# The attention-to-dense hand-over: first weight pieces split earlier, tail steps reordered per engine

### What is the reference?

```python
# attention, per batch and head
for t in range(S):
    y[:, :, t] = q_t @ state
    state = state + beta_t * outer(k_t, v_t - state^T k_t)      # k normalised
x = attn_out as (3072, 384)
# dense block, w_in 384 x 2048, w_out 2048 x 384
h = x @ w_in
sp = np.where(h > 20.0, h, np.log1p(np.exp(np.minimum(h, 20.0))))
x = (h * np.tanh(sp)) @ w_out
# experts, E = 8, F = 1024
P = balanced(exp(x @ w_gate))       # 8 rounds of row and column sums
for e in range(E):
    out += P[:, e:e + 1] * (np.maximum(x @ w1[e], 0.0) @ w2[e])
```

### What does the change do?

`DENSE_WEIGHTS` names three merge steps of the last chunk's first round (the last but one in all; `has_front` leaves the last one out). After its step X1 ScalarE loads the activation table of the dense block; after Z5 and after res ScalarE and VectorE split weight pieces 0 and 1. In the tail, the two dense steps are named by half: at "h" TensorE does its nine matmuls, at "g" ScalarE and VectorE do their part of the activation chain (with splits 2 and 3 in it, as before). TensorE's order is B2 x4, h0, B3 0, B3 1, h1, B3 2, B3 3, B5 x2; VectorE's is B2 x4, B3 0, B3 1, g0, B3 2, B3 3, g1, B5 x2.

```diff
--- before.py
+++ after.py
@@ -27,8 +27,9 @@
 RMAX = bass.bass_isa.ReduceOp.max
 RADD = bass.bass_isa.ReduceOp.add
 MERGES = [2, 4, 8, 16, 32, 64]
-ATTENTION_TAIL = ([("B2", g) for g in range(4)] + [("dense", -1), ("dense", 0)] + [("B3", g) for g in range(4)]
-                  + [("dense", 1), ("B5", 0), ("B5", 1)])
+DENSE_WEIGHTS = {("X", 1): -3, ("Z", 5): -2, "res": -1}
+ATTENTION_TAIL = ([("B2", g) for g in range(4)] + [("h", 0), ("B3", 0), ("B3", 1), ("h", 1), ("g", 0), ("B3", 2), ("B3", 3),
+                                                   ("g", 1), ("B5", 0), ("B5", 1)])
 
 
 class Scope:
@@ -237,6 +238,8 @@
                 name, g = step if isinstance(step, tuple) else (step, 0)
                 if bank == "M":
                     merge(step, c, w)
+                    if last_chunk(c) and has_front and step in DENSE_WEIGHTS:
+                        fill(DENSE_WEIGHTS[step], "w")
                 elif name == "B1":
                     back(name, g, c, w)
                 elif name[0] == "B":
@@ -257,8 +260,8 @@
         slot(C - 1, 0)
         slot(C - 1, 1, has_front=False)
         for name, g in ATTENTION_TAIL:
-            if name == "dense":
-                fill(g)
+            if name in "hg":
+                fill(g, name)
             else:
                 back(name, g, C - 1, W - 1)
 
@@ -695,7 +698,7 @@
             sp.dma_start(stage[n % 2][:], (w_in, w_out)[t][:, i * PIECE * CH:(i + 1) * PIECE * CH]).then_inc(staged[n % 2], 16)
 
     def pool_program(pool):
-        attention.pool(pool, lambda f: None)
+        attention.pool(pool, lambda f, what: None)
         nc.gpsimd.memset(two[:], 2.0).then_inc(two_ready, 1)
 
     def act_program(act, extra):
@@ -742,14 +745,15 @@
                         act.wait_ge(down_done, tb * FC)
                     nc.scalar.copy(x_hi[:, m, bass.ds((tb - 1) * TB, TB)], y_bank[m][:]).then_inc(xhi_ready, 1)
 
-        def fill(f):
-            if f < 0:
+        def fill(f, what):
+            if f < -AHEAD:
                 nc.scalar.preload_act_table_set("natural_log_exp_and_others")
+            elif f < 0:
                 act.wait_ge(*attention.k_read)
-                for n in range(AHEAD):
-                    split(n)
-                act.wait_ge(two_ready, 1)
-            else:
+                split(f + AHEAD)
+            elif what == "g":
+                if f == 0:
+                    act.wait_ge(two_ready, 1)
                 step(0, f, True)
 
         attention.act(act, fill)
@@ -799,11 +803,10 @@
                     nc.vector.tensor_tensor(x_lo[:, m, at], y_bank[m][:], x_hi[:, m, at].bitcast(F32),
                                             ALU.subtract).then_inc(xlo_ready, 1)
 
-        def fill(f):
-            if f < 0:
-                for n in range(AHEAD):
-                    split(n)
-            else:
+        def fill(f, what):
+            if f >= -AHEAD and f < 0:
+                split(f + AHEAD)
+            elif what == "g":
                 step(0, f, True)
 
         attention.dve(dve, fill)
@@ -842,7 +845,7 @@
                         last.then_inc(y_done, 1)
                 last.then_inc(down_done, 1)
 
-        attention.pe(pe, lambda f: f >= 0 and step(0, f, True))
+        attention.pe(pe, lambda f, what: what == "h" and step(0, f, True))
         run(pe, step)
 
     def h_read(f):
```

### Where does the old version spend its time?

One profiled execution on the slowest core, in us unless ns is written; L12 is line 12 of the kernel. 1 busy time (PEld: TensorE's weight loads), 2 busy tenths in 40 slices (PEclk: granted clock), 3 DMA queues, 4 the chain that ended last, 5 costly groups with the idle time before them and its releaser, 6 DMA issues.

```text
span 2452.0 us, 37208 instructions
## 1 busy us (share of the span) xinstructions
PE 2410.2 (98%) x15256; PEld 2027.0 (83%) x15256; DVE 1292.3 (53%) x2413; ACT 873.1 (36%) x1900; POOL 423.5 (17%) x344
## 2 busy tenths in 40 slices
PE   6999999999999999999999999999999999999999
PEld 5888888788888878888888888888888888888887
DVE  5777777597777756333333333333333333333344
ACT  5777877675666631111111111111111111111111
POOL 6676676000000000000000000000000000000000
PEclk9999999899999999999999999999999999999999
DMA  1110110120000010110110101101101011011013
GB/s 63 45 45 24 45 45 30 31 61 1 0 0 0 26 34 3 51 43 9 48 43 14 46 11 49 43 9 48 43 14 47 14 43 43 9 48 43 18 30 70
DMA packets 59020, 79.05 MB, mean 32 GB/s; under 512 B 37600, under 2 KB 38368, under 8 KB 56928
## 3 DMA queue, kind: packets, MB, share of 16 engines
q1 hardware_dynamic: 54400, 63.33, 8.2%
q10 hardware_dynamic: 4464, 13.50, 1.6%
HBM read 71.81 MB, written 5.01 MB: 31 GB/s over the span
## 4 chain that ended last, share of the span: by engine, by line
PE 91%; DVE 4%; ACT 2%; POOL 1%; issue 1%; ACTq 0%; DMA 0%; DVEq 0%; SPq 0%; POOLq 0%
PE ex_y L54 45%; PE ex_h L54 44%; ACT at_Z L357 1%; DVE at_gram L442 1%; PE ex_logits L54 1%; PE ex_y L534 1%; ACT at_T L359 1%; DVE at_X L405 1%; DVE de_w_lo L762 1%; DVE de_en L777 1%; DVE de_hg L790 0%; DVE de_g_lo L770 0%; DVE de_en L775 0%; POOL at_RT L336 0%; PE ex_logits L609 0%
## 5 line engine op out<-in xcount | busy, mean ns | idle before, releaser
L1212 DVE SCALAR_TENSOR_TENSOR ex_r_lo<-ex_h,ex_r_hi 128x512 fp32r<-128x512 f32 x384 | 264.6, 689 | 929.3 <-ACT ex_r_hi L1091 928.9
L1091 ACT ACTIVATE ex_r_hi<-ex_h 128x512 fp32r<-128x512 f32 x384 | 229.9, 599 | 1284.8 <-PE ex_h L54 1284.8
L54 PE MATMUL ex_h<-x_hi,ex_w_hi 128*128 128x512 f32 x1152 | 448.7, 389 | 0.0
L54 PE MATMUL ex_h<-x_hi,ex_w_lo 128*128 128x512 f32 x1152 | 448.7, 389 | 0.0
L54 PE MATMUL ex_y<-ex_r_hi,ex_w_hi 128*128 128x512 f32 x1152 | 448.7, 389 | 0.0
L54 PE MATMUL ex_y<-ex_r_lo,ex_w_hi 128*128 128x512 f32 x1152 | 448.7, 389 | 0.0
L54 PE MATMUL ex_y<-ex_r_hi,ex_w_lo 128*128 128x512 f32 x1152 | 448.7, 389 | 0.0
L54 PE MATMUL ex_h<-x_lo,ex_w_hi 128*128 128x512 f32 x1152 | 448.7, 389 | 0.0
L1041 POOL TENSOR_TENSOR ex_w_lo<-ex_stage,ex_w_hi 128x512 fp32r<-128x512 f32 x90 | 115.8, 1287 | 1698.4 <-ACT ex_w_hi L1073 1660.2
L54 PEld LDWEIGHTS ex_h<-x_hi,ex_w_hi 128*128 128x128 f32 x1152 | 216.4, 188 | 44.9 <-issue 0.2
L54 PEld LDWEIGHTS ex_h<-x_hi,ex_w_lo 128*128 128x128 f32 x1152 | 216.4, 188 | 44.9
(11 more groups left out here) (150 smaller groups left out, 3331.2 us busy)
## 6 DMA issues: line engine op xcount, KB each, us to landing
ex_stage<-w_exp SPq DMA_DIRECT2D x15, 1536.0 KB, 6.5
ex_pb<-p_rows SPq DMA_DIRECT2D x90, 256.0 KB, 3.4
at_qT<-q_t ACTq DMA_DIRECT2D x10, 512.0 KB, 4.3
at_v_in<-v ACTq DMA_DIRECT2D x11, 384.0 KB, 3.2
at_k_in<-k ACTq DMA_DIRECT2D x10, 384.0 KB, 4.9
out<-ex_stage SPq DMA_DIRECT2D x60, 64.0 KB, 1.9
de_stage<-w_in SPq DMA_DIRECT2D x8, 384.0 KB, 3.3
de_stage<-w_out SPq DMA_DIRECT2D x8, 384.0 KB, 3.2
```

Of the source, the lines that this page charges most:

```text
L54: return nc.tensor.matmul(out, lhsT, rhs, start=start, stop=stop)
L1091: nc.scalar.activation(r[0][:, j, :], h_bank[j][:], ACT.Relu).then_inc(hi_ready, 1)
L1212: nc.vector.scalar_tensor_tensor(out=r[1][:, j, :], in0=h_bank[j][:], scalar=0.0, in1=r[0][:, j, :].bitcast(F32), op0=ALU.max, op1=ALU.sub ...
```

### What were the times without the change?

| | us |
|---|---|
| measured, median of 3 | 2454.57 (2454.04 to 2455.87) |
| the profiled execution's own time | 2453.79 |
| its span in the profile | 2452.0 |
| TensorE busy in the span | 2410.2 (98%) |
| VectorE busy | 1292.3 (53%) |
| ScalarE busy | 873.1 (36%) |
| GpSimd busy | 423.5 (17%) |

### What did the forecast say?

Bound: a chain alternating between TensorE and VectorE up to the first down product. Tail -6 us (about 2 from waits, 4 from the clock) plus 1.9 us price gives -4.1 us: 2450.5 us, range 2446.5 to 2455.0.

### Did it help?

New time over old: 0.9982, so close to no change.

The changed kernel takes 2450.1 us (median of 21 runs, 2448.22 to 2453.81) against 2454.57 us (21 runs, 2452.9 to 2457.41): a ratio of 0.9982, 95% interval 0.9976 to 0.9988. That is 4.5 us less by the medians.

The account below looks back on a forecast made before the run.

Parts of the forecast that it names:

- the two waits: Tail: TensorE's idle 1.31 us for weight splits and 1.42 us for a VectorE addition go; about 2 of 2.7 us count.
- the price: Last round but one: VectorE's 1.82 us of splits and ScalarE's 1.28 us table load, 1.9 of 3.1 us on the path.
- the clock: Tail: with both gaps closed, the second up group and the attention matmuls around it run at full clock, 4 us less.
- both slow stretches of the tail: Tail's two up groups, each about 2.2 us slow from low clock; one stretch, over the first group, was to remain.
- That the clock fell because TensorE went idle: Tail: the clock fell as TensorE went idle, averaging 0.66 over the next 10.68 us.

### Why was the prediction right, and where its terms were off?

The kernels of this study by stretch, in us, one trace each. The first stretch is the last round but one, from its first cast of T2 to that of the last round; the second goes on to the end of the last B2; the tail goes from there to the first down product. "Low" is the time at half clock over the second and third stretch, from windows of 0.1 us at the falls and rises of the clock. Each ratio is against executions of the kernel before taken beside the run, whose median was 2454.57 us for the whole change, 2454.38 us for the filled gaps and 2453.93 us for the others.

| kernel | round before last | to the last B2's end | tail | sum | low | median, and ratio |
|---|---|---|---|---|---|---|
| before | 36.55 | 34.39 | 21.83 | 92.77 | 13.6 | 2454.57 |
| before, second trace | 36.55 | 34.40 | 22.58 | 93.53 | 17.1 | 2453.2 (one run) |
| before, TensorE's gaps filled | 36.55 | 34.49 | 18.36 | 89.40 | 3.4 | 2450.34, 0.9989 |
| early load and splits alone | 39.00 | 36.55 | 17.42 | 92.97 | 10.3 | 2453.61, 1.0001 |
| new order alone | 36.57 | 35.88 | 15.96 | 88.41 | 10.2 | 2448.89, 0.9983 |
| whole change | 39.02 | 36.12 | 13.20 | 88.34 | 6.8 | 2450.1, 0.9982 |
| whole change, prepared in the last round | 36.57 | 36.84 | 14.76 | 88.17 | 3.4 | 2450.65, 0.9987 |
| whole change, table load in the tail | 38.08 | 34.85 | 13.19 | 86.12 | 0 | 2447.01, 0.9973 |

**Main cause.** The whole change took 2450.1 us against 2454.57 us (ratio 0.9982, 0.9976 to 0.9988) because TensorE no longer stops for VectorE in the tail: from the last B2 to the first down product 13.20 us instead of 21.83. By these traces about half of that is the waits themselves (4.0 us) and half the clock (4.7 us), which stayed low where TensorE had gaps. The new order brings it: the order alone took 2448.89 us, ratio 0.9983. The early table load and splits alone bring nothing: 2453.61 us, ratio 1.0001.

**The time forecast, 2450.5 us, in a range of 2446.5 to 2455.0: right.** Of the reasons given, the two waits gone and the price in the last round but one are in the trace. On the clock it was right only in the net: both slow stretches of the tail went, not one, and the trace has one in the last round instead. Three terms were mis-sized (2 us too little for the waits, 0.6 us too much for the clock, 1.0 us too little for the price), and their errors cancel in good part, which is luck.

**The waits: forecast about 2 us, measured 4.0.** The forecast took two waits of TensorE, 1.31 us for the splits behind the last B2 and 1.42 us for VectorE's addition in the second pair of B3, and counted 2 of their 2.7 us. The first is gone. The order at equal clock is worth more than the 1.42 us of the second wait. With the early splits and the old order the tail took 17.42 us, of which the second up group took 3.72 us at low clock; at full clock such a group took 2.16 us in the kernel before with its gaps filled, so the tail would be about 15.9 us (an estimate). The whole change takes 13.2 us: 2.7 us less. The prediction read the second wait (1.42 us) from a trace with a low clock, in which TensorE reached it late. At full clock TensorE comes earlier, and the same wait is 2.07 us (old order with early splits). Here, then, the wait was shorter in the trace with the low clock than what it cost at full clock.

**The clock: forecast 4 us, measured 4.7 in the tail and -1.3 in the last round, 3.4 together.** 21.83 - 1.31 - 2.66 - 13.20 = 4.66 us remain for the clock in the tail. The forecast had it that one slow stretch would be left in the tail, over the first up group. None was left there: that group took 2.15 us instead of 4.22. But the trace after has a slow stretch of 6.8 us in the last round instead, which costs 36.12 - 34.85 = 1.3 us there. The new order alone, whose program is the kernel before up to the tail, has it too and pays 35.88 - 34.39 = 1.5 us, so it doesn't take the splits to bring it. Whether they make it more frequent is not shown: it is in both traces with table load and splits in the last round but one, and in one of the four traces whose program is the kernel before up to the tail.

**That the clock fell because TensorE went idle: wrong in one half.** An idle TensorE is not needed for it. In the kernel before the fall came at 463.26 us, 0.08 us ahead of the end of the last B2 (its last eight matmuls and two windows of TensorE: length, busy us and count, clock, DMA share, GB/s):

```profile
462.28 1.06 PE L54 MATMUL ex_logits<-at_R,at_gram 128*128 128x48 f32 x8
...
462.00:463.00 1.00, 1.00 (x11) 1.00 0.00 0
463.00:464.00 1.00, 0.34 (x3) 0.63 0.00 0
```

In its second trace the fall came 0.2 us behind that end, with the order alone 1.0 us behind it. With the gap filled it fell all the same, at 462.80 us, with TensorE busy before and after. What the gaps bear on is how long the clock stays low. With five unread matmuls in each of TensorE's two gaps of the tail, the low time shrank from 13.6 and 17.1 us to 3.4 us, and the kernel before, otherwise unchanged, took 2450.34 us against 2454.38 us (ratio 0.9989, 0.998 to 0.9998). Extra work that makes the kernel faster shows that the clock has a large share in the outcome. The Trainium skill (TensorE: Matmul & The Clock Gate, section "What's actually happening") says that the throttled state is the default and that activity releases it; the recovery under filler matmuls agrees, while the fall in a row of small matmuls without any gap is more than an idle engine explains.

The other executions bear the clock's share out. The granted clock, averaged over an execution and then over the executions, was 0.9938 in the kernel before (30 of them), 0.9951 in the whole change (21), and 0.9957 in the kernel before with its gaps filled (11). As 2 x (1 - clock) x length that is an estimate of 30, 24 and 21 us at half clock. These means hold the program's start too, where the low time also varies, and don't say where the clock was low.

**The price: forecast 1.9 us, measured 2.9 at full clock** (2.47 us in the round before last, 0.46 us in the last). 0.94 us of it is ScalarE's table load of 1.28 us: with the load alone put back into the tail the first stretch was 38.08 us instead of 39.02, and the kernel took 2447.01 us (ratio 0.9973, 0.9962 to 0.9984), the fastest of all, though its interval overlaps that of the whole change. In all eight executions with the load in the tail the mean clock was 0.996 or 0.997, with the whole change 0.9951 on average, so the higher clock is no accident of one trace; why it is higher is open. The load had cost nothing in its old place, where ScalarE idled. The rest, 1.53 and 0.46 us, comes with the two splits: VectorE's subtractions and ScalarE's roundings before them, which the forecast left out and for which VectorE waited 0.36 us. The subtractions took 3.21 us, not the 1.82 us on which the forecast counted, since GpSimd was at work beside them. VectorE and GpSimd in the trace of the whole change:

```profile
425.68 1.16 POOL L325 TENSOR_TENSOR at_Z<-at_NT,at_mask 128x512 f16<-128x512 f16 x1
...
425.97 1.68 DVE L766 TENSOR_TENSOR de_w_lo<-de_stage,de_w_hi 128x768 fp32r<-128x768 f32 x1 [0.36 <-ACT de_w_hi L708]
...
426.80 1.88 POOL L336 TENSOR_TENSOR at_rest<-at_gram,at_NT 128x512 f32<-128x512 f32 x1
```

The split begins while a GpSimd instruction runs and lasts 0.73 us longer than the usual 0.95; it ends at 427.65, which is 0.81 us after that instruction's end at 426.84, about its own length. The next GpSimd instruction takes 1.88 us where its kind takes 1.16, and ends 1.03 us after the split. Each waited for the other. Moved to the last round, where GpSimd has nothing to do, the same two splits took 0.96 us each. The Trainium skill (SBUF — State Buffer, section "Who interferes with whom") says that a VectorE instruction with both inputs in SBUF contends with a GpSimd one that reads SBUF, and that whichever comes first holds the shared port while the other is blocked; these rows agree.

That the splits' contention was the larger part of the price is not shown. With the preparation moved to the last round the splits were short and the price still 2.45 us, table load in it: that speaks for the delay of a full chain as most of it, wherever it is put.

**Sum.** In the traces, at full clock: price +2.9, idle time -1.3, order -2.7, so -1.1 us; the clock adds -3.4 us: -4.4 us. The forecast's sum was +1.9 - 2 - 4 = -4.1 us. The early preparation by itself costs more at full clock (2.9 us) than the gap that it closes (1.3 us); the rest came back by the clock, which stayed high in the tail of the whole change and not in that of the order alone (15.96 us, with the gap of 1.32 us and 3.4 us of low clock). So the order alone (sum 88.41 us) and both parts (88.34 us) end level.

**Open.** The split into waits and clock is worked out from single traces. Where the clock falls in the last round varies between the traces, and the study doesn't show what sets it. A gap ahead of the fall doesn't by itself: the whole change had one at 449 us (TensorE busy for 0.20 of 1.00 us) and the clock fell at 452.1 us, while with the table load in the tail the like gap at 447 us (0.23 of 1.00 us) was followed by full clock throughout.

### What carries over to other kernels?

Where engines walk a common list, ask of each hand-over which engine stands behind work that it doesn't need yet: letting TensorE start the next product, and VectorE finish the short additions first, cost nothing here and brought all of the gain. Before you move work out of one engine's gap, ask whether the chain that takes it is full: the table load cost nothing where ScalarE idled, and 0.94 us of its 1.28 where it didn't. And when a stretch runs at half clock, look at TensorE's gaps: here they cost more than their own length, for filling them with matmuls that nobody reads gained 4.0 us in the medians.

### What did the runs show of the hardware?

- Ten matmuls without a reader, in two gaps of TensorE of 1.3 and 1.4 us, cut the time at half clock from 13.6 us or more to 3.4 us and the kernel by 4.0 us in the medians (ratio 0.9989, 0.998 to 0.9998).
- The granted clock fell at 463.26 us at the end of a row of fp32 matmuls of 48 columns without a gap in the profile, and in the last round of the whole change it stayed at half for 6.8 us with TensorE busy for 6.69 of 6.80 us. Busy time by the profile doesn't vouch for the clock.
- A VectorE fp32 subtraction of 128x768 from SBUF, 0.95 us alone, took 1.68 and 1.53 us beside GpSimd, whose instruction stretched from 1.16 to 1.88 and 1.75 us.
